# Block 0 of the feed-forward: its tokens read back before the last expert unit ends, that unit's rows added by a 0/1 matrix

### What does this kernel compute?

```python
# experts: e is the token's expert, p the softmax of its logits
h = np.maximum(x[b, s] @ w1[e], 0.0)         # 512 -> 1024
out[b, s] = p[e] * (h @ w2[e])               # 1024 -> 512
# feed-forward on x = out
x_prev = np.concatenate([np.zeros((B, 1, D)), x[:, :-1, :]], axis=1)
xk = mu_k * x + (1.0 - mu_k) * x_prev
xr = mu_r * x + (1.0 - mu_r) * x_prev
k = np.maximum(xk @ w_k, 0.0)
v = k * k @ w_v
r = 1.0 / (1.0 + np.exp(-(xr @ w_r)))
return r * v
```

### What was edited?

- Ahead of the units, ScalarE writes zeros to the first 384 rows of `y_dram`, and TensorE and ScalarE make `num_row`, the weights of those 384 tokens along the free dimension.
- GpSimd's loop over the units stops one short, and the last unit is written out by itself. SyncE reads the first three tiles of `y_dram` into `early` when the units but the last have been scattered and the last unit's h products are done.
- GpSimd makes `into`, a 0/1 matrix of the last unit's 256 slots by the 384 tokens. ScalarE and VectorE split the last unit's y in high (`yh`) and low (`yl`) parts. TensorE transposes `early` into four banks and adds the products of `yh` and `yl` with `into` there; VectorE multiplies the banks by `num_row` into `yT`. Tiles 0 to 2 are no longer read back, weighted and transposed in the old way; the last unit is still scattered for the other blocks.
- GpSimd takes over from VectorE the low parts of the last two late weight chunks, those of `w_r`, and the weighting of the even tiles. The transposes of tiles 3 to 6 move behind the first four blocks of k products.
- VectorE's loop over the experts is unrolled fully. Some small tiles move to other addresses.

The diff, with declarations cut:

```diff
@@ -138,12 +138,18 @@
         kk, mix = c_bufs[0:KK], c_bufs[KK:]
         ro_bufs = lay(KEEP, TEMP, *[(f"r_sb{i}", [P, D]) for i in range(3)], *[(f"o_sb{i}", [P, D]) for i in range(3)])
         r_sb, o_sb = ro_bufs[0:3], ro_bufs[3:6]
+        LOW1 = PART1 + HL // 2
+        early, yh, yl = lay(LOW1, LOW1 + 4 * KD * F, ("early", [P, 3, D]), ("yh", [P, 2, D], F32R), ("yl", [P, 2, D], F32R))
+        YT_ROW = 4 * BLOCKS * (HB + 1)
+        (into,) = lay(RAW + 4 * (HB + 1), RAW + YT_ROW, ("into", [P, 2, HB], F32R))
+        (iota_hb,) = lay(RAW + YT_ROW + 4 * (HB + 1), RAW + 2 * YT_ROW, ("iota_hb", [P, HB]))
         WR_TILE = 8
         (wr_raw,) = lay(TEMP - 4 * KD * D, TEMP, ("wr_raw", [P, 2, 2 * D]))
         assert TEMP - 4 * KD * D >= KEEP + 4 * WR_TILE * D
         wr_parts = [x.rearrange("p (c o) n -> p c (o n)", o=2) for x in (wrh, wrl)]
 
-        cand, placed_in, shifted = lay(TEMP + 7168, REST, *[(n, [P, NT, E]) for n in ("cand", "placed_in", "shifted")])
+        cand, placed_in, shifted, expd, runT = lay(
+            TEMP + 7168, REST, *[(n, [P, NT, E]) for n in ("cand", "placed_in", "shifted", "expd")], ("runT", [NT, P]))
         slot_row, col_hit, slot_col = lay(PART1, RAW, ("slot_row", [P, NT, P], F16), *[(n, [P, NT, COLS], F16) for n in ("col_hit", "slot_col")])
         slots, same, iota_tok, iota_unit, behind_unit, unit_e, unit_start = lay(
             TEMP + 16384, REST, ("slots", [P, COLS], U32), ("same", [P, E * NT]), ("iota_tok", [P, NT, E]), ("iota_unit", [1, UNITS_MAX + 1]),
...
@@ -340,9 +349,20 @@
 
             total = all_units(sp)
             for a in range(2):
+                sp.wait_ge(y_out[a], total * 16)
+                sp.sem_inc(s["sp_passed"], 1)
+            sp.wait_ge(s["h_ps"], total * 4)
+            sp.sem_inc(s["sp_passed"], 1)
+            for n in range(3):
+                sp.dma_start(early[:, n, :], y_dram[n * P:(n + 1) * P, :]).then_inc(y_in[n], 16)
+
+            for a in range(2):
                 sp.wait_ge(y_out[a], total * 16 + 16)
+                sp.sem_inc(s["sp_passed"], 1)
             sp.wait_ge(s["x_ps_done"], total * 2 + 2)
-            for n in range(NT):
+            for n in range(3, NT):
+                if n == 6:
+                    sp.wait_ge(s["yl_done"], 2)
                 if n == WR_TILE:
                     sp.wait_ge(s["wrl_done"], 2)
                 sp.dma_start(keep[:, n, :], y_dram[n * P:(n + 1) * P, :]).then_inc(y_in[n], 16)
@@ -431,25 +451,64 @@
             pool.wait_ge(s["slots_done"], 1)
             fetch(slots)
             pool.wait_ge(s["plan_done"], 1)
+            pool.wait_ge(s["y_zeroed"], 16)
             total = all_units(pool)
-            with pool.Fori(0, total) as u:
+
+            def columns(u):
                 c = pool.value_load(unit_col[0:1, bass.ds(u, 1)], min_val=0, max_val=COLS - 2)
                 next_c = pool.value_load(unit_col[0:1, bass.ds(u + 1, 1)], min_val=0, max_val=COLS - 2)
-                pool.wait_ge(s["x_ps_done"], u * 2 + 2)
+                return c, next_c
+
+            def fetch_next(begun, next_c):
+                pool.wait_ge(s["x_ps_done"], begun * 2)
                 pool.tensor_copy(x_slots[:, :], slots[:, bass.ds(next_c, 2)]).then_inc(s["x_slots_done"], 1)
-                pool.wait_ge(s["x_slots_done"], u + 1)
+                pool.wait_ge(s["x_slots_done"], begun)
                 pool.sem_inc(s["pool_passed"], 1)
                 fetch(x_slots)
+
+            def send(begun, a, c):
+                pool.wait_ge(y_out[a], begun * 16)
+                pool.sem_inc(s["pool_passed"], 1)
+                pool.tensor_copy(y_slots[:, a:a + 1], slots[:, bass.ds(c + a, 1)]).then_inc(s["y_slots_done"], 1)
+                pool.wait_ge(s["y_slots_done"], begun * 2 + a)
+                pool.wait_ge(s["y_done"], begun * 2 + a)
+                pool.wait_ge(y_out[1 - a], begun * 16 + a * 16)
+                pool.sem_inc(s["pool_passed"], 1)
+                pool.indirect_dma_start(out=y_dram[:, :], out_offset=bass.IndirectOffsetOnAxis(ap=y_slots[:, a:a + 1], axis=0),
+                                        in_=y_sb[a], in_offset=None).then_inc(y_out[a], 16)
+
+            pool.sem_inc(s["y_slots_done"], FIRST)
+            with pool.Fori(0, total - 1) as u:
+                c, next_c = columns(u)
+                fetch_next(u + 1, next_c)
                 for a in range(2):
-                    pool.wait_ge(y_out[a], u * 16 + 16)
-                    pool.sem_inc(s["pool_passed"], 1)
-                    pool.tensor_copy(y_slots[:, a:a + 1], slots[:, bass.ds(c + a, 1)]).then_inc(s["y_slots_done"], 1)
-                    pool.wait_ge(s["y_slots_done"], u * 2 + a + 1)
-                    pool.wait_ge(s["y_done"], u * 2 + FIRST + a + 1)
-                    pool.wait_ge(y_out[1 - a], u * 16 + a * 16 + 16)
-                    pool.sem_inc(s["pool_passed"], 1)
-                    pool.indirect_dma_start(out=y_dram[:, :], out_offset=bass.IndirectOffsetOnAxis(ap=y_slots[:, a:a + 1], axis=0),
-                                            in_=y_sb[a], in_offset=None).then_inc(y_out[a], 16)
+                    send(u + 1, a, c)
+
+            c, next_c = columns(total - 1)
+            fetch_next(total, next_c)
+            pool.tensor_copy(last_tok[:, :], slots[:, bass.ds(c, 2)]).then_inc(s["last_tok_done"], 1)
+            pool.wait_ge(s["part_l"], PARTS + E * CH - CH_LATE)
+            pool.iota(iota_hb, pattern=[[1, HB]], base=0, channel_multiplier=0,
+                      allow_small_or_imprecise_dtypes=True).then_inc(s["iota_hb_done"], 1)
+            pool.wait_ge(s["iota_hb_done"], 1)
+            pool.wait_ge(s["last_tok_done"], 1)
+            for a in range(2):
+                pool.tensor_scalar(into[:, a, :], iota_hb, last_tok[:, a:a + 1], None, ALU.is_equal).then_inc(s["into_done"], 1)
+            for n in range(3):
+                pool.wait_ge(y_in[n], 16)
+            send(total, 0, c)
+            for ch in range(CH - CH_LATE, CH):
+                pool.wait_ge(s["part_h"], (E - 1) * CH + ch + 1)
+                pool.tensor_tensor(out=parts[0][1][:, ch, :], in0=raw[:, ch, :], in1=parts[0][0][:, ch, :].bitcast(F32),
+                                   op=ALU.subtract).then_inc(s["part_l"], 1)
+            send(total, 1, c)
+            for ch in range(2):
+                pool.wait_ge(s["wrh_done"], ch + 1)
+                pool.tensor_tensor(out=wr_parts[1][:, ch, :], in0=wr_raw[:, ch, :], in1=wr_parts[0][:, ch, :].bitcast(F32),
+                                   op=ALU.subtract).then_inc(s["wrl_done"], 1)
+            for n in range(4, NT, 2):
+                pool.wait_ge(y_in[n], 16)
+                pool.tensor_scalar(keep[:, n, :], keep[:, n, :], num[:, n:n + 1], None, ALU.mult).then_inc(s["yw_pool"], 1)
             for a in range(2):
                 pool.wait_ge(x_in[a], total * 16 + 16)
 
@@ -489,6 +548,8 @@
                     store_x(t - 1)
             keep_copy(NT - 1)
             store_x(NT - 1)
+            act.dma_start(y_dram[0:HB, :].rearrange("(n p) d -> p n d", p=P),
+                          zrows.unsqueeze(1).to_broadcast([P, 3, D])).then_inc(s["y_zeroed"], 16)
 
             act.wait_ge(s["exp_in"], 1)
             act.activation(expd[:, :, :], shifted[:, :, :], ACT.Exp).then_inc(s["exp_done"], 1)
@@ -517,6 +578,9 @@
             act.wait_ge(s["x_stored"], 16 * NT)
             for a in range(2):
                 x_high(0, a)
+            act.wait_ge(s["num_row_ps"], 1)
+            act.activation(num_row[:, :], psU[:, 0:HB], ACT.Copy).then_inc(s["num_row_done"], 1)
+            act.wait_ge(s["y_zeroed"], 16)
             act.wait_ge(s["plan_done"], 1)
             with act.Fori(0, E // UNROLL) as ep:
                 for j in range(UNROLL):
@@ -545,10 +609,17 @@
 
 
             total = all_units(act)
+
+            def y_high(a):
+                act.wait_ge(s["y_done"], total * 2 + a)
+                act.activation(yh[:, a, :], y_sb[a], ACT.Copy).then_inc(s["yh_done"], 1)
+
+            y_high(0)
             act.wait_ge(s["wr_in"], 16)
-            act.wait_ge(s["y_ps"], total * 2 + FIRST)
+            act.wait_ge(s["h_ps"], total * 4)
             for c in range(2):
                 act.activation(wr_parts[0][:, c, :], wr_raw[:, c, :], ACT.Copy).then_inc(s["wrh_done"], 1)
+            y_high(1)
 
             def y_weighted(n):
                 act.wait_ge(y_in[n], 16)
...
@@ -593,29 +666,23 @@
                 act.activation(r_sb[t], bank[4 + t % 2][:, :], ACT.Sigmoid).then_inc(s["r_done"], 1)
 
             act.wait_ge(s["num_done"], 1)
-            y_weighted(1)
-            yT_copy(1)
-            y_weighted(3)
-            y_weighted(5)
-            act.wait_ge(s["yT_dve"], 2)
-            act.wait_ge(s["yT_act"], 1)
             act.wait_ge(s["edge_done"], 1)
             act.wait_ge(s["omu_done"], 1)
             mix_high(0, 0, 0, first=True)
+            for n in range(3, NT, 2):
+                y_weighted(n)
```

(172 more changed lines are left out.)

### What did one profiled run look like?

How to read it: one execution, slowest core, us unless ns; L and a number is a source line. 1 busy time by engine, 2 the same in 40 slices (tenths; PEclk the granted TensorE clock), 3 DMA queues, 4 the chain that set the end, 5 groups by cost and what they waited for, 6 DMA issues and landing times.

```text
span 471.9 us, 8162 instructions
## 1 busy us (share of the span) xinstructions
PE 443.7 (94%) x2895; PEld 399.7 (85%) x2896; DVE 263.5 (56%) x421; ACT 193.6 (41%) x306; POOL 94.7 (20%) x102
## 2 busy tenths in 40 slices
PE   6799998579999999999999992899999999999997
PEld 6798897578989898989898981798899889889985
DVE  2776895673747474748383835885154454615401
ACT  1134332063636363635353532786245344624400
POOL 2535760421414141414141410000000000000000
PEclk9899999799999999999999997899999999999999
DMA  6999973153565756565658404400100010010001
GB/s 214 408 401 341 344 303 113 45 174 142 187 264 174 281 188 267 186 258 186 259 189 344 156 22 144 146 1 0 46 24 0 22 44 0 0 44 22 1 22 44
DMA packets 28476, 70.88 MB, mean 150 GB/s; under 512 B 3170, under 2 KB 4194, under 8 KB 28452
## 3 DMA queue, kind: packets, MB, share of 16 engines
q1 hardware_dynamic: 22946, 57.95, 33.8%
q0 software_dynamic: 2816, 9.18, 5.2%
q10 hardware_dynamic: 2690, 3.44, 2.0%
HBM read 59.79 MB, written 10.76 MB: 150 GB/s over the span
## 4 chain that ended last, share of the span: by engine, by line
PE 90%; DMA 4%; DVE 2%; issue 1%; POOL 1%; SPq 1%; ACT 0%; DVEq 0%; POOLq 0%; ACTq 0%
PE bank L1038 24%; PE bank L1040 24%; PE bank L1039 24%; PE bank L967 3%; PE bank L943 2%; PE bank L956 2%; PE bank L977 2%; PE bank L985 2%; PE bank L1049 2%; PE bank L931 2%; DMA keep<-y_dram 1%; PE bank L992 1%; DMA decay<-powers_dram 1%; POOL slot_col L420 1%; DMA powers_dram<-pw 1%
## 5 line engine op out<-in xcount | busy, mean ns | idle before, releaser
L1038 PE MATMUL bank<-xh,wh 128*128 128x256 f32 x256 | 72.6, 284 | 2.4 <-DVE xl L790 2.4
L806 DVE TENSOR_TENSOR wl<-raw,wh 128x1024 fp32r<-128x1024 f32 x64 | 73.4, 1219 | 1.6 <-ACT wh L508 1.6
L1040 PE MATMUL bank<-xh,wl 128*128 128x256 f32 x256 | 72.6, 283 | 0.0
L1039 PE MATMUL bank<-xl,wh 128*128 128x256 f32 x256 | 72.6, 283 | 0.0
L508 ACT ACTIVATE wh<-raw 128x1024 fp32r<-128x1024 f32 x64 | 61.7, 1052 | 1.5 <-issue 1.4
L1038 PEld LDWEIGHTS bank<-xh,wh 128*128 128x128 f32 x256 | 49.2, 192 | 3.0 <-DVE xl L790 2.7
L1038 PE MATMUL bank<-wh,hh 128*128 128x512 f32 x128 | 50.7, 396 | 0.0
L1039 PE MATMUL bank<-wl,hh 128*128 128x512 f32 x128 | 50.0, 391 | 0.0
L1040 PE MATMUL bank<-wh,hl 128*128 128x512 f32 x128 | 50.0, 390 | 0.0
L1039 PEld LDWEIGHTS bank<-xl,wh 128*128 128x128 f32 x256 | 49.2, 192 | 0.3
L1040 PEld LDWEIGHTS bank<-xh,wl 128*128 128x128 f32 x256 | 49.2, 192 | 0.0
(11 more groups left out here) (161 smaller groups left out, 842.9 us busy)
## 6 DMA issues: line engine op xcount, KB each, us to landing
raw<-in_w_dram SPq DMA_DIRECT2D x64, 512.0 KB, 6.3
qk_sb<-in_qk_dram SPq DMA_DIRECT2D x12, 512.0 KB, 6.7
kv_sb<-in_kv_dram SPq DMA_DIRECT2D x12, 512.0 KB, 5.6
x_dram<-keep ACTq DMA_DIRECT2D x12, 256.0 KB, 5.8
keep<-y_dram SPq DMA_DIRECT2D x12, 256.0 KB, 5.8
out_dram<-o_sb SPq DMA_DIRECT2D x12, 256.0 KB, 2.0
raw<-in_w_k_dram SPq DMA_DIRECT2D x4, 512.0 KB, 10.0
raw<-in_w_v_dram SPq DMA_DIRECT2D x4, 512.0 KB, 7.5
```

Of the source, the lines that this page charges most:

```text
L806: dve.tensor_tensor(parts[1 - p][1][:, c, :], raw[:, c, :], parts[1 - p][0][:, c, :].bitcast(F32), ALU.subtract).then_inc(s["part_l"], 1)
L1038: pe.matmul(ps, lhsT=a_high, rhs=b_high, start=start, stop=False)
L1039: pe.matmul(ps, lhsT=a_high, rhs=b_low, start=False, stop=False)
L1040: return pe.matmul(ps, lhsT=a_low, rhs=b_high, start=False, stop=stop)
```

### How fast was the old version?

| | before |
|---|---|
| time, median of 3 runs | 473.73 us (473.35 to 474.17) |
| span of the profiled execution (its own time is not listed apart from the three) | 471.9 us |
| TensorE matmul busy | 443.7 us, 94% |
| VectorE busy | 263.5 us, 56% |
| ScalarE busy | 193.6 us, 41% |
| GpSimd busy | 94.7 us, 20% |
| TensorE's share of the chain that ended last | 90% |

### What was predicted before the run?

TensorE was taken to bound the kernel (busy 94% of the span), with ScalarE becoming the limit behind the last unit. From 473.73 us, 5.3 gained there and 0.3 lost ahead of the units gave 468.7 us, range 466.5 to 471.3.

### What happened to the run time?

Slower: a run takes 0.55% more time than it did.

| | before | changed |
|---|---|---|
| median of 20 runs each | 473.81 us | 477.18 us |
| span of the profiled execution | 471.9 us | 475.4 us |
| its own time | | 477.45 us |
| GpSimd busy | 94.7 us | 112.5 us |

The changed kernel is slower: the ratio of its times to those of the kernel before is 1.0055, with a 95% interval of 1.003 to 1.0079, which is 2.6 us (1.4 to 3.7); the medians themselves lie 3.4 us apart.

A forecast was written before the change was run, and what follows sets the result against it.

The forecast's parts named there:

- The change acts where TensorE idles, behind the last unit: After the last unit's final product, copied out at 284.5 us, TensorE idled until the first k product at 300.89 us.
- The extra products and copy ahead of the first unit hide mostly behind VectorE's x halves, 0.3 us lost: Ahead of the first unit: the added matrix products and copy mostly overlap VectorE's x halves, costing 0.3 us.
- The mix pipeline opens the k products about 7 us behind the last copy of y: After the last unit: VectorE's weighting, then about 2.5 us of mix, start k products near 291.5 us, 9.4 us earlier.
- the strongest case for the other side: First block: GpSimd's subtractions and weighting run slow, tiles 4 and 6 late, all gain lost, 475 us; chance of slower 0.06.
- GpSimd's two late weight halves end just before the last store, which stays near 286: End of the units: GpSimd's two halves, 2.355 us each, finish just before the last store, near 286 us.
- ScalarE becomes the limit; from the first k to the first r product some 23.5 us: First block: ScalarE's work limits; k products start near 291.5 us, first r product near 315 instead of 320.10, 5.3 us gained.
- the five tiles: After the first mix, near 296 us, ScalarE weights five tiles as they land, until about 301 us.
- the last blocks: End of ScalarE's work before the first r product: three more k blocks and a copy, about 3.5 us.
- TensorE alone: Behind the last unit: k products 9.4 us earlier, 1.9 us back for sixteen moved transposes, so TensorE would save 7.3 us.

### Why was the prediction wrong?

The forecast was 468.7 us, a gain of 5 us; the changed kernel is 2.6 us slower than the one before (ratio 1.0055, 1.003 to 1.0079). Two new costs ate the gain. One is that VectorE's first mix, on the path to the first feed-forward product, is held up by GpSimd's subtraction of the w_r low parts: 3.65 us instead of 0.62. With that subtraction moved to VectorE behind the mix (and four tiles read into other memory, so that their reads don't wait for it) the kernel took 473.99 us, level with the kernel before (0.9995). The other is a wait of TensorE ahead of the units, about 1.9 us. With that wait moved alone, and the mix still held up, the kernel stood at 0.9969 of the one before (0.9932 to 1.0006); with both mended it took 471.78 us (0.9947). In the profiles the mix costs the more, 3.4 us against 1.9, with 1.5 us more at TensorE's low clock behind the wait; by the times either may be the larger, since the intervals are as wide as the steps.

**"The change acts where TensorE idles, behind the last unit": right, but not all of it acts there.** Between the last copy of y and the first k product the time fell from 16.35 to 10.38 us.

**"The extra products and copy ahead of the first unit hide mostly behind VectorE's x halves, 0.3 us lost": the first step that failed.** The engines' work does hide. What doesn't is the order on TensorE: its wait for ScalarE's copy of `num_row` stood in front of the wait for the plan and the loads of the plan's values, so these began only when the copy ended at 97.86 us, and the first h product started at 100.99. From the last step of `num` to it, the time grew from 5.01 to 6.91 us. The zero fill and `num_row` alone, put into the kernel before, made it 6.98; with the wait moved into the units it was 5.18, and the kernel took 474.01 us beside 476.42 us for the one before. In five more profiles with the wait moved it was 5.04 to 5.95; in the three of them near 5.9 the second gather of x landed late and TensorE waited 0.9 to 1.4 us for it. I priced instructions and not the loads that show in the profile only as "issue".

**"The mix pipeline opens the k products about 7 us behind the last copy of y": the second step that failed, and the larger one in the profile.** It took 10.38 us. The pieces were sized rightly: with the w_r parts on VectorE it took 7.00, 6.98 and 7.02 us in three kernels. What I left out is that an instruction of VectorE that reads two operands from SBUF waits for one of GpSimd that is under way. I named two engines in each other's way as the strongest case for the other side, at a chance of 0.06 for slower, but the wrong way round: GpSimd slow beside VectorE and tiles 4 and 6 late, not VectorE's mix behind GpSimd. And I took GpSimd's 2.355 us from a row of the attention without looking what VectorE did at that time. The trace of the kernel before shows it in the attention. First the group of VectorE's line 678, durations in ns as least, median and most; then VectorE's and GpSimd's timelines at the same time:

```profile
L678 DVE TENSOR_TENSOR dstate<-state,pw x8: 680/2232/2237, 20.3 to 68.5; 128x512 f32<-128x512 f32 x8
```

```profile
61.69 1.29 DVE L667 TENSOR_TENSOR AT<-bank,decay 128x512 f32<-128x512 f32 x2 [0.32 <-PE bank L943]
62.89 2.23 DVE L678 TENSOR_TENSOR dstate<-state,pw 128x512 f32<-128x512 f32 x1
```

```profile
62.22 2.35 POOL L401 TENSOR_TENSOR wl<-raw,wh 128x1024 fp32r<-128x1024 f32 x1 [1.75 <-ACT wh L468]
```

GpSimd's subtraction ends at 64.57 us, and `dstate`, both of whose inputs lie in SBUF, ends 0.55 us after it. The two products `AT`, one of whose inputs lies in PSUM, are not slowed. The Trainium skill states this in "SBUF — State Buffer", section "Who interferes with whom": a VectorE instruction with two SBUF inputs contends with a GpSimd instruction that reads SBUF, and the order of issue decides which of them blocks. The traces agree: the mix that began 1.44 us into GpSimd's two subtractions ended 0.43 us after them, and `yT` from PSUM, 0.51 us a piece beside the same subtraction, was not held up.

**"GpSimd's two late weight halves end just before the last store, which stays near 286": wrong by 1 us.** They ended at 290.52 us, 0.46 us behind the end of the last copy of y, and the last store began 2.64 us behind the start of that copy instead of 1.59. In the changed kernel nothing came of it: ScalarE's five tiles, weighted after the late mix, lay ready (3.17 us without a wait). No run moved these halves back to VectorE.

**"ScalarE becomes the limit; from the first k to the first r product some 23.5 us": right.** It was 23.86 us, and 23.86 again with both costs mended, and TensorE waited 1.4 us for ScalarE's copies ahead of the first r product. Some terms were off and made up for each other: the five tiles were weighted by 15.2 us behind the last y copy and not by 16.5, the k work then waited for TensorE, and the last blocks took 4.1 us and not 3.5. The terms as given add up to 315.35 us, a gain of 4.75 us where the forecast took 5.3; with both costs mended the stretch from y to r was 30.84 us, 4.7 us less than in the profile of before. (TensorE alone would by its terms have saved 7.5 us, not 7.3; the forecast doesn't use it.) Before, those two marks stood 35.56 us apart in the profile at hand, but 34.14 and 34.91 us in two other executions of that same code. So up to 1.4 us of the gain that was counted on was the chance of one trace, which happened to be long there.

**TensorE's clock, in no term of the sum.** Before, the low clock fell into the idle time and the transposes (granted 0.70 over 285 to 302 us, 1.00 over 302 to 322 us). Now the first k products come behind 6.28 us of idle time, at 0.32 us instead of 0.18 us each, at a granted clock of 0.57 over 4 us. Filling that gap with transposes gained 1.6 us up to the block's own transposes and nothing in the whole (477.58 us), since ScalarE was not ready sooner and the low clock came back behind a wait of 2.05 us. In a version with both costs mended, and with the first r product waiting for four of ScalarE's five transposed copies only, the same filling brought the time from y to r from 29.20 to 28.22 us; that version stood at 0.9909 of the kernel before (0.9875 to 0.9943) with it and at 0.9956 (0.9931 to 0.9981) without, intervals that overlap a little.

**What stays open.** The low clock behind the first h product costs 1.5 us (188.4 instead of 186.9 us from the first h product to the last y), in two profiles 2.5. It appeared in all six profiles with the wait ahead of the plan (2.5 or 3.7 us of idle time), in three of six with the wait moved, and in one of two with the old head. More transposes there did not prevent it. Whether the change makes it more frequent can't be told from so few. The kernel with both costs mended gained 2.5 us and not the 4.7 of its marks behind y. Its profile has 0.9 us of late gather and 1.5 us of low clock ahead of and in the units, and 0.4 us more outside of the span, which together would cover that; how often the first two come in the other executions isn't known.

### What carries over to other kernels?

Before work is handed to an idle GpSimd, look in the trace for what VectorE does while GpSimd computes: an instruction there with two SBUF operands that has two durations (0.68 and 2.23 us here) prices the move. Ahead of a loop whose bounds are loaded from memory, put a wait that the first iterations don't need behind those loads, since the loads take time that no busy row shows (moving the wait brought the first product 1.7 us nearer here). And where idle time of TensorE shrinks but doesn't vanish, count the products behind it at the low clock (1.6 us here), and look whether the engine that feeds the next ones would have been ready any sooner.

### What did the runs show of the hardware?

- GpSimd was held up too: the weighting of two tiles took it 5.20 us beside VectorE's work on two SBUF operands, and 3.27 us for the same pair in another kernel where VectorE did nothing. In the attention of the kernel before its product `kdec` took 1.60 us where VectorE's `dstate` started in the same hundredth of a microsecond and took its short 0.68 us, and 1.06 us where VectorE ran nothing of the kind.
- The device time was longer than the span by 1.77 us in the median of the kernel before, and by 1.98 us in the changed kernel and 2.0 to 2.4 us in the versions of it in which GpSimd weights tiles. In the one in which GpSimd weights none it was 1.77 us again. So that work on GpSimd comes with 0.2 to 0.6 us outside of the span, where no profile shows it; why isn't known, since it ends some 165 us before the span does.
